# The diagonal bonus of a chunked RWKV attention, laid into the score matrix by GpSimd

### What is the reference?

```python
for t in range(S):                                        # attention, per batch and head
    cur = einsum('bhd,bhe->bhde', u[None] * kt, vt)       # the bonus of the step itself
    y[:, :, t] = einsum('bhd,bhde->bhe', rt, state + cur)
    state = wt[..., None] * state + einsum('bhd,bhe->bhde', kt, vt)
x = y.transpose(0, 2, 1, 3).reshape(B, S, 384)
h = relu(x @ w_in)                                        # 384 -> 1024
h = h * sigmoid(conv3(h))                                 # three taps along the sequence
x = h @ w_out                                             # 1024 -> 384
xn = (x - mean) / sqrt(var + 1e-6) * g_ln
out = x + relu(xn @ w_ch1) @ w_ch2                        # 384 -> 1536 -> 384
```

### What was edited?

For tiles 3 to 11, four GpSimd instructions, one for each pair of heads, write the identity times the bonus into the score buffer: the bonus stands on the diagonal and zero elsewhere. VectorE then copies the raw scores over it wherever `later` is not zero, in place of the multiplication by the mask. `bv` is not made for these tiles and its three transposes on TensorE are gone, so the first product into each quarter of the bank starts the sum. `v` times scores then brings the bonus term with it. The table `AFTER` is another one for all steps from the second block of group 0 on; only a part of its diff is shown.

```diff
@@ AFTER (order of the attention steps between the MLP steps; core of it)
-            ("hidden2", 0, 1): [("bv", 3), ("mid", 3)],
+            ("hidden2", 0, 1): [("fetch", 20), ("mid", 3)],
+            ("hidden2", 0, 3): [("diag", 3)],
...
-            ("project2", 0, 6): [("load_w", 6), ("bv", 4)],
-            ("hidden2", 0, 10): [("mask", 4), ("scan2", 5), ("ru", 5)],
...
+            ("hidden2", 0, 7): [("r", 4), ("weights", 18), ("weights", 19), ("diag", 4), ("fetch", 21),
+                                ("weights", 20), ("k", 4), ("y", 3), ("w", 5)],
+            ("hidden2", 0, 10): [("mask", 4), ("scan2", 5)],
...
+            ("hidden2", 0, 11): [("y", 4), ("k", 5), ("ruk", 5), ("diag", 5), ("r", 5)],
+            ("project2", 0, 9): [("mid", 5)],
             ("gate", 1, 0): [("mask", 5)],
...
-            ("hidden2", 3, 6): [("bv", 10), ("row_k", 11), ("ke", 10), ("mask", 10), ("sums", 11)],
-            ("gate", 4, 0): [("bv", 11)],
+            ("hidden2", 3, 5): [("diag", 10)],
+            ("hidden2", 3, 6): [("ke", 10), ("mask", 10), ("sums", 11)],
+            ("hidden2", 3, 9): [("diag", 11), ("row_k", 11)],
+            ("hidden", 4, 1): [("mask", 11)],
@@ -696,7 +715,8 @@
                     sp.wait_ge(m_y, n - G + 1)
                     if goes_on(n - G):
                         sp.wait_ge(m_kv, states(n - G) + 1)
-                    sp.wait_ge(s_bv, n - G + 1)
+                    if n - G < DIAG_FROM:
+                        sp.wait_ge(s_bv, n - G + 1)
                     sp.wait_ge(s_vmid, n - G + 2)
                 sp.dma_start(v_in[b][:, :].rearrange("p (h d) -> p h d", h=H),
                              v[seq, :, t0:t0 + P, :].rearrange("h s d -> s h d")).then_inc(ld_v[b], 16)
@@ -819,6 +839,15 @@
                 pool.tensor_tensor(by_head(bv[n % 2]), by_head(v_in[n % G]),
                                    bonus[:, :].unsqueeze(2).broadcast_to([P, H, D]), ALU.mult)\
                     .then_inc(s_bv, 1)
+
+            def diagonals(n):
+
+                pool.wait_ge(s_bonus, n + 1)
+                pool.wait_ge(m_y, n if n > ONE_FROM else n - 1)
+                for a in range(PAIRS):
+                    last = pool.tensor_tensor(scores_of(n)[:, a, :, :], ident[:, :].unsqueeze(1).broadcast_to([P, 2, P]),
+                                              bonus[:, 2 * a:2 * a + 2].unsqueeze(2).broadcast_to([P, 2, P]), ALU.mult)
+                last.then_inc(s_diag, 1)
 
             def middles(n):
 
@@ -880,6 +909,8 @@
                     bonus_rk(n)
                 elif kind == "bv":
                     bonus_values(n)
+                elif kind == "diag":
+                    diagonals(n)
                 elif kind == "middle":
                     middles(n)
                 elif kind == "x" and not edge(n):
@@ -1197,14 +1228,21 @@
                         dve.wait_ge(m_y, n - 1)
                     elif n == 0:
                         dve.wait_ge(s_later, 2)
+                    if n >= DIAG_FROM:
+                        dve.wait_ge(s_diag, n - DIAG_FROM + 1)
                     for e, q in enumerate((pair_a, pair_b)):
-                        dve.tensor_tensor(
-                            scores_of(n)[:, :, e, :], q[:, :].rearrange("p (a s) -> p a s", s=P),
-                            later[:, :].unsqueeze(1).broadcast_to([P, PAIRS, P]), ALU.mult)\
-                            .then_inc(s_sc, 1)
+                        to, raw = scores_of(n)[:, :, e, :], q[:, :].rearrange("p (a s) -> p a s", s=P)
+                        if n >= DIAG_FROM:
+                            dve.copy_predicated(to, later[:, :].bitcast(mybir.dt.uint16).unsqueeze(1)
+                                                .broadcast_to([P, PAIRS, P]), raw).then_inc(s_sc, 1)
+                        else:
+                            dve.tensor_tensor(to, raw, later[:, :].unsqueeze(1).broadcast_to([P, PAIRS, P]),
+                                              ALU.mult).then_inc(s_sc, 1)
                 elif kind == "sums":
                     dve.wait_ge(s_ruk, n + 1)
-                    if n:
+                    if n > DIAG_FROM:
+                        dve.wait_ge(s_diag, n - DIAG_FROM)
+                    elif n:
                         dve.wait_ge(s_bv, n)
                     dve.reduce_sum(bonus[:, :], by_head(ruk), AX.X).then_inc(s_bonus, 1)
                 elif kind == "state":
@@ -1428,10 +1466,18 @@
 
                     pe.wait_ge(ld_v[b], 16 * (c + 1))
                     y_free(item)
-                    pe.wait_ge(s_bv, n + 1)
-                    for a in range(KD):
-                        pe.matmul(y_ps[:, a * P:(a + 1) * P], bv[n % 2][:, a * P:(a + 1) * P], ident[:, :],
-                                  start=a == 0, stop=False, is_transpose=True, skip_group_check=True)
+                    if n < DIAG_FROM:
+                        pe.wait_ge(s_bv, n + 1)
+                        for a in range(KD):
+                            pe.matmul(y_ps[:, a * P:(a + 1) * P], bv[n % 2][:, a * P:(a + 1) * P], ident[:, :],
+                                      start=a == 0, stop=False, is_transpose=True, skip_group_check=True)
+                    begun = set(range(4)) if n < DIAG_FROM else set()
+
+                    def first_of_rows(i):
+
+                        new = i % 4 not in begun
+                        begun.add(i % 4)
+                        return new
 
                     def rows_32(i):
                         return y_ps[32 * (i % 4):32 * (i % 4) + 32, i // 4 * P:(i // 4 + 1) * P]
@@ -1440,13 +1486,13 @@
                         pe.wait_ge(s_state, states(n))
                         for i in range(HD // 32):
                             pe.matmul(rows_32(i), state[n % 2][0:ROW1, i // 3, 32 * (i % 3):32 * (i % 3) + 32],
-                                      r_mid[n % 2][0:ROW1, i // 3, :], start=False, stop=False,
+                                      r_mid[n % 2][0:ROW1, i // 3, :], start=first_of_rows(i), stop=False,
                                       skip_group_check=True)
                     pe.wait_ge(s_sc, 2 * (n + 1))
                     for i in range(HD // 32):
                         if i % 3 != 1:
                             pe.matmul(rows_32(i), v_in[b][:, 32 * i:32 * i + 32],
-                                      scores_of(n)[:, i // 3, i % 3 // 2, :], start=False, stop=False,
+                                      scores_of(n)[:, i // 3, i % 3 // 2, :], start=first_of_rows(i), stop=False,
                                       skip_group_check=True)
                     pe.wait_ge(s_vmid, n + 2)
                     for e in range(2):
```

More of the change, by code:

```diff
@@ L174, in rwkv_mlp_kernel @@
         s_ru, s_ruk, s_bonus, s_bv = sem("s_ru"), sem("s_ruk"), sem("s_bonus"), sem("s_bv")
-        s_vmid = sem("s_vmid")
+        s_vmid, s_diag = sem("s_vmid"), sem("s_diag")
         s_blank, m_kv, s_grown, s_state = sem("s_blank"), sem("m_kv"), sem("s_grown"), sem("s_state")
@@ L235, in rwkv_mlp_kernel @@
         TURNED = 6
+        DIAG_FROM = 3
         def lows(count):
@@ L381, in rwkv_mlp_kernel @@
             ("turn", 0): [("kv", 2), ("scan1", 3)],
-            ("hidden2", 0, 0): [("state", 2), ("scan2", 3), ("ruk", 3)],
-            ("hidden2", 0, 1): [("bv", 3), ("mid", 3)],
[L384 to L394, removed]
@@ L395, in rwkv_mlp_kernel @@
-            ("hidden2", 0, 8): [("scan1", 5)],
-            ("project2", 0, 6): [("load_w", 6), ("bv", 4)],
-            ("hidden2", 0, 9): [("x", 3)],
-            ("project2", 0, 7): [("sc", 4), ("ke", 4)],
-            ("hidden2", 0, 10): [("mask", 4), ("scan2", 5), ("ru", 5)],
-            ("project2", 0, 8): [("middle", 5), ("weights", 21), ("x", 4), ("load_v", 5)],
-            ("hidden2", 0, 11): [("y", 4), ("k", 5), ("mid", 5), ("sums", 5), ("r", 5)],
-            ("gate", 1, 0): [("mask", 5)],
@@ L403, in rwkv_mlp_kernel @@
[L403 to L409, removed]
+            ("hidden2", 0, 0): [("state", 2), ("scan2", 3), ("ruk", 3), ("sums", 3)],
+            ("hidden2", 0, 1): [("fetch", 20), ("mid", 3)],
@@ new lines, in rwkv_mlp_kernel @@
+            ("project2", 0, 0): [("load_w", 5), ("fetch", 14), ("weights", 10), ("weights", 11), ("w", 4),
+                                 ("scan1", 4), ("weights", 12)],
+            ("hidden2", 0, 3): [("diag", 3)],
+            ("project2", 0, 1): [("ke", 3)],
+            ("hidden2", 0, 4): [("load_r", 4), ("load_r", 5)],
+            ("project2", 0, 2): [("ru", 4), ("weights", 13), ("weights", 14), ("mask", 3), ("kv", 3), ("sc", 3)],
+            ("hidden2", 0, 5): [("state", 3), ("scan2", 4)],
@@ new lines, in rwkv_mlp_kernel @@
+            ("project2", 0, 3): [("weights", 15), ("fetch", 15), ("weights", 16)],
+            ("hidden2", 0, 6): [("mid", 4)],
+            ("project2", 0, 4): [("ruk", 4), ("sums", 4), ("weights", 17), ("pads_w", 6)],
+            ("hidden2", 0, 7): [("r", 4), ("weights", 18), ("weights", 19), ("diag", 4), ("fetch", 21),
```

(122 more changed lines are left out.)

### Where does the old version spend its time?

One profiled execution on the slowest core, in us unless ns is written; L12 is line 12 of the kernel. 1 busy time (PEld: TensorE's weight loads), 2 busy tenths in 40 slices (PEclk: granted clock), 3 DMA queues, 4 the chain that ended last, 5 costly groups with the idle time before them and its releaser, 6 DMA issues.

```text
span 343.4 us, 8553 instructions
## 1 busy us (share of the span) xinstructions
PE 332.1 (97%) x3184; PEld 311.3 (91%) x3184; DVE 244.0 (71%) x529; ACT 141.6 (41%) x343; POOL 68.7 (20%) x152
## 2 busy tenths in 40 slices
PE   6888999999999999999999999999999999999996
PEld 6767868999998999999899999899999999998996
DVE  4988788999897777597767598687785612766222
ACT  2215765636474222374312275412374412754110
POOL 5654001242301132000324010332030100100100
PEclk9989999999999999999999999999999999999999
DMA  9956825923143320344521354140000100000101
GB/s 153 221 128 190 279 72 155 258 42 57 23 71 68 52 69 3 45 51 65 113 52 19 44 85 56 38 90 2 2 4 0 42 6 2 0 3 1 48 0 46
DMA packets 89251, 22.79 MB, mean 66 GB/s; under 512 B 83423, under 2 KB 87674, under 8 KB 89210
## 3 DMA queue, kind: packets, MB, share of 16 engines
q1 hardware_dynamic: 87984, 21.84, 31.4%
q10 hardware_dynamic: 1226, 0.41, 0.7%
HBM read 19.87 MB, written 2.36 MB: 65 GB/s over the span
## 4 chain that ended last, share of the span: by engine, by line
PE 90%; DVE 4%; ACT 1%; DMA 1%; issue 1%; POOL 1%; DVEq 0%; ACTq 0%; POOLq 0%
PE hid L621 14%; PE hid L625 12%; PE hid L622 12%; PE acc L633 7%; PE acc L634 7%; PE acc L641 4%; PE acc L640 3%; PE acc L1484 3%; PE pair_a L1405 3%; PE pair_a L633 2%; PE y_ps L1442 2%; PE pair_a L634 2%; PE pair_b L634 2%; PE pair_b L641 2%; PE pair_b L633 2%; PE pair_a L640 2%
## 5 line engine op out<-in xcount | busy, mean ns | idle before, releaser
L1071 ACT ACTIVATE g_hi<-hid 128x256 fp32r<-128x256 f32 x58 | 22.2, 384 | 93.9 <-PE acc L641 80.8
L621 PE MATMUL hid<-xc_hi,w_hi 128*128 128x256 f32 x216 | 54.8, 286 | 1.3 <-DVE xc_lo L1304 0.8
L1324 DVE SCALAR_TENSOR_TENSOR g_lo<-hid,g_hi 128x256 fp32r<-128x256 f32 x58 | 24.4, 420 | 43.0 <-ACT g_hi L1071 43.0
L622 PE MATMUL hid<-xc_hi,w_lo 128*128 128x256 f32 x216 | 52.9, 277 | 0.0
L1092 DVE SCALAR_TENSOR_TENSOR cg<-h_all,cols,cg 128x256 f32<-128x256 f32 x96 | 46.1, 481 | 8.5 <-ACT cg L1034 7.7
L621 PEld LDWEIGHTS hid<-xc_hi,w_hi 128*128 128x128 f32 x216 | 40.6, 188 | 3.9 <-ACT xc_hi L1063 1.5
L622 PEld LDWEIGHTS hid<-xc_hi,w_lo 128*128 128x128 f32 x216 | 40.6, 188 | 0.0
L633 PE MATMUL acc<-w_hi,g_hi 128*128 128x384 f32 x116 | 40.0, 345 | 0.0
L634 PE MATMUL acc<-w_lo,g_hi 128*128 128x384 f32 x116 | 39.1, 337 | 0.0
L621 PE MATMUL hid<-x_hi,win_hi 128*128 128x258 f32 (+1 forms) x144 | 38.5, 296 | 0.4 <-ACT x_hi L983 0.3
L622 PE MATMUL hid<-x_hi,win_lo 128*128 128x258 f32 (+1 forms) x144 | 36.7, 283 | 0.0
(11 more groups left out here) (196 smaller groups left out, 762.1 us busy)
## 6 DMA issues: line engine op xcount, KB each, us to landing
v_in<-in_v SPq DMA_DIRECT2D x12, 192.0 KB, 3.2
lent<-in_moe_w_ch SPq DMA_DIRECT2D x6, 384.0 KB, 5.3
lent<-in_moe_w_in SPq DMA_DIRECT2D x6, 256.0 KB, 4.6
lent<-in_moe_w_out SPq DMA_DIRECT2D x4, 384.0 KB, 6.9
w_two<-in_w SPq DMA_DIRECT2D x6, 192.0 KB, 5.7
k_two<-in_k SPq DMA_DIRECT2D x6, 192.0 KB, 5.2
bv<-in_k SPq DMA_DIRECT2D x6, 192.0 KB, 3.2
ruk<-in_r SPq DMA_DIRECT2D x6, 192.0 KB, 3.0
```

The lines of the kernel that those rows point to most:

```text
L621: pe.matmul(out_ps, wh, xh, start=i == 0, stop=False)
L622: pe.matmul(out_ps, wl, xh, start=False, stop=False)
L1071: act.activation(relu_parts(n, j)[0], hid[j % 2][:, 0:GP], ACT.Relu)\
L1324: dve.scalar_tensor_tensor(out=low, in0=hid[j % 2][:, 0:GP], scalar=0.0, in1=high.bitcast(F32), op0=ALU.max, op1=ALU.subtract).then_inc(s_ ...
```

### How fast was the old version?

| | |
|---|---|
| time, median of 3 (range) | 344.19 us (343.74 to 345.39) |
| span of the profiled execution | 343.4 us |
| TensorE matmul busy | 332.1 us, 97% |
| TensorE weight load busy | 311.3 us, 91% |
| VectorE busy | 244.0 us, 71% |
| ScalarE busy | 141.6 us, 41% |
| GpSimd busy | 68.7 us, 20% |
| chain that ended last | PE 90%, DVE 4%, ACT 1%, DMA 1%, issue 1%, POOL 1% |

### Did it help?

Change in run time: -0.37%.

The changed kernel takes 343.13 us (median of 13 runs, 342.82 to 344.81) against 344.18 us of the kernel before on the same chip. The ratio is 0.9963, 95% interval 0.9946 to 0.9981: faster by about 1.05 us, a third of the 3.1 us that were forecast. It lies inside the range of 339.5 to 344.3 us.

The account below looks back on a forecast made before the run. The prediction took TensorE to bound the kernel where the change acts: 344.2 us, less 3.8 for the transposes, plus 0.7 for late GpSimd copies and worse order, gives 341.1 us, range 339.5 to 344.3 us.

Parts of the forecast that it names:

- That TensorE sets the time, so that what is taken off it comes off the end: Where the change acts TensorE bounds the kernel, so work taken off it should shorten the end nearly in full.
- That the transposes give 0.42 us a tile, 3.8 us in all: On TensorE in the y step, removing three transposes of bv per tile saves 0.42 us, 3.8 us for nine tiles.
- That a predicated copy costs as much as the multiplication: In VectorE's masking, two predicated copies cost about the same as the two multiplication passes of 0.69 and 0.68 us.
- That GpSimd's four writes lie beside the path: On GpSimd, four writes per tile, 2.2 to 2.5 us, replace a 0.95 us multiplication; some 13 us more, beside TensorE's path.
- That 0.7 us would cover late GpSimd copies and a worse order: Charge of 0.7 us for halo copies on GpSimd coming 1 to 2 us late and steps the new order places worse.
- The rival: Predicated copies at twice the multiplication's cost add 12.3 us on VectorE; about 347 us; slower by over 0.5% had chance 0.09.

### Why was the prediction right in direction and wrong in size?

**That TensorE sets the time, so that what is taken off it comes off the end: right.** With the three transposes of `bv` (`v` times the bonus) alone left out, and the steps in the order of the kernel before, the kernel took 341.31 us against 344.24. With neither transposes nor `bv`, and the scores copied by predicate, it took 341.12 us against 344.15. The saving came off almost in full.

**That the transposes give 0.42 us a tile, 3.8 us in all: wrong in size.** The 0.42 us was read as the step from the first transpose to the product behind it. What counts is the step from the MLP product ahead of them: it fell from 0.60 to 0.28 us in the changed kernel and to 0.26 us in the run without transposes, so a tile gives 0.32 to 0.34 us, as read at tile 11. Nine tiles give 2.9 to 3.1 us, and runs in which nothing else stood in the way measured 2.9 and 3.0. This step is short by 0.8 us.

**That a predicated copy costs as much as the multiplication: right.** 0.745 and 0.727 us against 0.687 and 0.679, some 1 us of VectorE's time in all, and none of the kernel's: 341.12 us with predicated copies against 341.31 us with multiplications.

**That GpSimd's four writes lie beside the path: nearly right.** The four that lay the bonus on the diagonal of the score buffer took 3.1 us a tile and not 2.2 to 2.5, and 28.2 us in all. The rate of the multiplication that was dropped gives 4 * 256 / 384 * 0.95 = 2.5 us, so the lower end had no source; undisturbed the four took 2.33 us, and beside VectorE's work up to 5.11. Without them, in the new order of steps, the kernel took 342.97 us and not 343.13. By single traces they cost 0.6 us.

**That 0.7 us would cover late GpSimd copies and a worse order: the step that failed most.** Order and writes together cost 343.13 - 341.12 = 2.0 us, where 0.7 was charged. The main cause of the missing gain is the new order of the steps, the table `AFTER` of the changed kernel. With the writes left out the kernel took 342.97 us in the new order and 341.12 us in the old one, 1.85 us apart. A part of that can be the hand-over between GpSimd and VectorE, which the run in the new order kept. Most of the loss lies in the second block of group 0, from 56 to 92 us, where VectorE was nearly full. There the bonus sum of tile 3 was moved ahead of a low part of the MLP, and TensorE waits 0.64 us for that low part in place of 0.15. Without the writes TensorE also waits 0.5 us for k of tile 5, whose load the new order issues later. The changed kernel does not show that wait; it has two more waits for low parts, of 0.16 and 0.46 us, that come only with the writes, and so reaches k later.

**Where the order's cost comes from.** Going back to the old order did not help. With the whole change in the old order, the steps that write the diagonal put in near each bonus sum and masking, the kernel took 349.01 us, and VectorE waited 14.2 us for scores that GpSimd had not finished. Some 4.4 us of the loss came at one place, where the writes of a tile stood in GpSimd's queue behind a step that waited for a load; without it an estimate is 344.6 us, still above 343.13. Before, only the y step, some steps behind the masking, waited for the bonus. Now the masking itself waits for the bonus sum and then 2.3 to 5.1 us of writes, and the sum of tile 3 was moved forward through the fullest stretch of VectorE. The prediction saw that the four writes must fit in and worked out their duration; what has to be moved to start them early it left in a charge of 0.7 us that it took from no row.

The sum by medians, each step against its neighbour: -3.03 us for the transposes and `bv` gone with the copies by predicate, +1.85 us for the new order, +0.16 us for the writes, together -1.0 us, against -1.05 us measured. The rival, that the predicated copy costs twice the multiplication and the kernel takes about 347 us, did not happen.

Left open is how the 2.0 us split between order and writes: medians give the order 1.85 us, single traces 1.0 us, and the one trace of the new order without the writes is of the longest of its 12 executions (345.32 us). Whether a different table, or better places for the writes in the old one, would keep the writes in time at less than that cost was not tried.

### What carries over to other kernels?

The gain from work removed from the busiest engine is the change of the step between its neighbours, not the step between the removed instructions; check it at both ends before multiplying by the number of tiles. When a slow helper engine's result gets a reader earlier than before, price the whole chain that has to move (here sum, writes, masking), and look at what it now stands ahead of in each in-order queue. A reorder is best judged with the mechanism held fixed: the same new table cost 1.85 us without `bv` and 2.1 us in the kernel before, and with the transposes gone but `bv` kept it ate the gain whole (344.61 us, against 341.31 us in the old order).

### What did the runs show of the hardware?

**GpSimd and VectorE slow each other.** In the changed kernel the four writes of tile 4 ran beside VectorE's splitting of weights. Their timelines:

```profile
76.90 5.11 POOL L848 TENSOR_TENSOR scores<-ident,bonus 128x256 f32<-128x256 f32 x4 [1.75 <-DVE bonus L1247]
...
78.89 1.36 DVE L1289 TENSOR_TENSOR wout_lo<-lent,wout_hi 128x768 fp32r<-128x768 f32 x1
80.18 1.36 DVE L1289 TENSOR_TENSOR w_lo<-raw,w_hi 128x768 fp32r<-128x768 f32 x1
```

The same two splits in the kernel before, with GpSimd idle:

```profile
79.17 0.95 DVE L1251 TENSOR_TENSOR wout_lo<-lent,wout_hi 128x768 fp32r<-128x768 f32 x1
80.04 0.95 DVE L1251 TENSOR_TENSOR w_lo<-raw,w_hi 128x768 fp32r<-128x768 f32 x1
```

A split goes from 0.95 to 1.36 us, and the four writes from 2.33 us, which they take when undisturbed (as near 180 us in the whole change in the old order), to 5.11 us. The Trainium skill, page "SBUF — State Buffer", section "Who interferes with whom", says that a VectorE instruction with two SBUF inputs contends with a GpSimd instruction that reads SBUF. The trace agrees: the splits read two SBUF tensors. It is not so for every such instruction: a split with a scale factor, which also reads two SBUF tensors, ran beside the writes of tile 3 in 1.02 us, as it does in the kernel before (1.02 us at 64.12 us):

```profile
65.42 1.02 DVE L1293 SCALAR_TENSOR_TENSOR w_lo<-lent,cols,w_hi 128x768 fp32r<-128x768 f32 x1 [0.33 <-issue]
```

The predicated copies took 720 to 760 ns in all nine tiles. They never ran beside the writes, for which they wait, so they show nothing on that.

**A wait of TensorE cost more than its length.** In the whole change in the old order TensorE waited 2.67 us and then ran at a lower clock. The windows around it (PE is the first of the busy times, the clock stands third from the end):

```profile
178.00:184.00 6.00, 3.33 (x24) 3.06 (x23) 1.80 (x4) 1.36 (x3) 5.07 (x9) 0.96 0.17 34
184.00:188.00 4.00, 4.00 (x20) 4.00 (x21) 0.78 (x2) 0.25 (x1) 0.36 (x1) 0.63 0.00 0
188.00:196.00 8.00, 8.00 (x102) 7.67 (x102) 7.59 (x17) 1.84 (x6) 2.06 (x4) 1.00 0.24 31
```

The granted clock was 0.63 on the average of 184 to 188 us, as it was at the lower level of 1.2 GHz for most of it and back at 2.4 GHz at its end. By an estimate from these windows that loses 4 * 0.37 + 6 * 0.04 = 1.7 us, on top of the wait. The Trainium skill, page "TensorE: Matmul & The Clock Gate", section "Part 1: The HAM clock gate", says that the clock of an idle array is gated to half and comes back with activity; the trace agrees, with 0.58 and 0.42 us for the products right behind the wait that take 0.36 and 0.28 us elsewhere.
